# Reordering VectorE's routing pieces and ScalarE's squares in the last attention heads

### Which function is being tuned?

```python
scores = q @ k.T / sqrt(64) + cum[:, None] - cum[None, :]      # causal, cum = cumsum(log(clip(f)))
attn = exp(scores - max); attn /= attn.sum() + 1e-9
x = (attn @ v), heads side by side                              # 2304 x 512
logits = normalize(x) @ normalize(expert_emb).T / tau
e = argmax(logits); gate = softmax(logits)[e]
y = gate * (relu(x @ w1[e]) @ w2[e])                            # w1 512 x 1024, w2 1024 x 512
h = y @ w_in; out = (relu(h) + log1p(exp(-abs(h)))) @ w_out     # w_in 512 x 2048, w_out 2048 x 512
```

### Which lines change?

Only orders change, and one sum is computed in two parts. On VectorE `early_routing` moves from behind the third and fourth piece of work of a step to a place ahead of the third maxima; `place` is cut in three (`offsets`, `positions`, `next_base`), which for group 1 go to steps 27, 28 (behind the copies) and 29; `square_sums(1)` moves to the front of step 27; the sum of the logits over 8 heads becomes a sum over 7 heads ahead of the eighth's normalization and one addition behind it. On ScalarE one square of a step goes behind the first exponentials and the rest, with the load of an expert's first chunk, behind the last copy; norms and exps of the routing come one step earlier. On TensorE the rank matmuls go ahead of the second transposes.

```diff
-            SQUARES = {TAIL: range(0, 4), TAIL + 1: range(4, 7), TAIL + 2: range(7, 10), TAIL + H: range(10, 13), TAIL + H + 1: range(13, 15)}
+            SQUARES = {TAIL: range(1, 4), TAIL + 1: range(5, 8), TAIL + 2: range(9, 10), TAIL + H: range(11, 14)}
+            SQUARE = {TAIL: 0, TAIL + 1: 4, TAIL + 2: 8, TAIL + H: 10, TAIL + H + 1: 14}
@@ def act_step
                 if has(h, 0, NH):
                     probs(h, s, [0])
+                if in_tail(h) and h in SQUARE:
+                    if h == TAIL:
+                        act.wait_ge(x_ready, 2 * H)
+                    if h == TAIL + H:
+                        act.wait_ge(x_ready, 3 * H)
+                    square_block(SQUARE[h])
...
+                if isinstance(h, int) and h in (21, 27):
+                    norms((h - TAIL) // H)
                 if isinstance(h, int) and h in (22, 28):
-                    norms((h - TAIL) // H)
-                if isinstance(h, int) and h in (23, 29):
                     exps((h - TAIL) // H)
                 if has(h, 0, NH - 2) and not (isinstance(h, int) and h == 0):
                     high_k(h + 2, s, (h + 2) // 2 if isinstance(h, int) else batch[0] * 4 + (s + 2) // 2)
-                if in_tail(h) and h < NH:
-                    if h == TAIL:
-                        act.wait_ge(x_ready, 2 * H)
-                    if h == TAIL + H:
-                        act.wait_ge(x_ready, 3 * H)
+                if has(h, 1, NH + 1):
+                    evac(h - 1, s - 1, 3)
+                if in_tail(h):
                     for j in SQUARES.get(h, []):
                         square_block(j)
-                    if h == 24:
-                        src, dst = expert_chunk(1, 0)
-                        act.dma_start(dst, src).then_inc(raw_loaded[0], 16)
+                if isinstance(h, int) and h == 24:
+                    src, dst = expert_chunk(1, 0)
+                    act.dma_start(dst, src).then_inc(raw_loaded[0], 16)
                 if not isinstance(h, int):
                     first_weights(batch[0], s - 2)
-                if has(h, 1, NH + 1):
-                    evac(h - 1, s - 1, 3)
@@ VectorE
+            def seven_heads(h):
+
+                first = (h - (H - 1)) * NB // H if isinstance(h, int) else loop_block(h)
+                dve.wait_ge(x_ready, h)
+                nv.tensor_reduce(batch_logits(h, first), lgh[:, 0:H - 1, :, :].rearrange("p h b e -> p b e h"),
+                                 AX.X, ALU.add).then_inc(lg_part, 1)
@@ normalize, the eighth head of a batch
+                    lg = batch_logits(h, first)
                     dve.wait_ge(x_ready, h + 1)
-                    nv.tensor_reduce(lg.rearrange("p e b -> p b e"), lgh[:, :, :, :].rearrange("p h b e -> p b e h"),
-                                     AX.X, ALU.add).then_inc(lg_sum, 1)
+                    dve.wait_ge(lg_part, turn_of(h) + 1)
+                    nv.tensor_tensor(lg, lg, lgh[:, H - 1, :, :], ALU.add).then_inc(lg_sum, 1)
@@ early_routing
                 if h == 27:
                     count_before(1)
+                    square_sums(1)
+                    offsets(1)
                 if h == 28:
-                    place(1)
                     shift(1)
                 if h == 29:
                     gate(1)
+                    next_base(1)
@@ dve_step
                     maxima(h, s, [0, 1])
                 if has(h, 1, NH + 1):
                     evac(h - 1, s - 1, 0)
+                if in_tail(h):
+                    early_routing(h)
...
-                if in_tail(h):
-                    early_routing(h)
+                if isinstance(h, int) and h == 28:
+                    positions(1)
+                if (s - 2) % H == H - 1 and not (isinstance(h, int) and not 2 <= h < NH):
+                    seven_heads(h - 2)
                 if has(h, 2, NH + 2):
                     normalize(h - 2, s - 2)
...
-                if isinstance(h, int) and h == 27:
-                    square_sums(1)
@@ pe_step
+                if st and h in RANKS:
+                    ranks(RANKS[h])
                 if turn:
                     transposes(h - 1, s - 1, 1)
...
-                if st and h in RANKS:
-                    ranks(RANKS[h])
```

More of the change, by code:

```diff
@@ L904, in evac, with turn_of, batch_logits @@
                 nv.tensor_copy(pT_sb[:, s % 2, a:b], bank(4, b - a)).then_inc(ptD, 1)
+            def turn_of(h):
+                return h // H if isinstance(h, int) else batch[0]
+            def batch_logits(h, first):
+                second = isinstance(h, int) and h >= 2 * H
+                lg = ROUTE[1]["lg"][:, :, :] if second else ROUTE[0]["lg"][:, :, bass.ds(first, NB)]
+                return lg.rearrange("p e b -> p b e")
+            def seven_heads(h):
[3 more added lines that the diff above has]
+                                 AX.X, ALU.add).then_inc(lg_part, 1)
             def normalize(h, s):
@@ L928, in normalize @@
                 if hh == H - 1 and not last:
+                    lg = batch_logits(h, first)
                     dve.wait_ge(x_ready, h + 1)
-                    second = isinstance(h, int) and h >= 2 * H
-                    lg = ROUTE[1]["lg"][:, :, :] if second else ROUTE[0]["lg"][:, :, bass.ds(first, NB)]
-                    nv.tensor_reduce(lg.rearrange("p e b -> p b e"), lgh[:, :, :, :].rearrange("p h b e -> p b e h"),
-                                     AX.X, ALU.add).then_inc(lg_sum, 1)
+                    dve.wait_ge(lg_part, turn_of(h) + 1)
+                    nv.tensor_tensor(lg, lg, lgh[:, H - 1, :, :], ALU.add).then_inc(lg_sum, 1)
                 elif last:
@@ L940, in normalize @@
                     else:
-                        dve.wait_ge(lg_part, 1)
+                        dve.wait_ge(lg_part, B)
                         nv.tensor_tensor(lg, lg, lgh[:, H - 1, :, :], ALU.add).then_inc(lg_sum, 1)
@@ L1020, in place, with offsets @@
             def place(g):
+                offsets(g)
+                positions(g)
+                next_base(g)
+            def offsets(g):
                 t, q = parts(g)
-                lo, hi = GROUP_BLOCKS[g]
                 first = t["before"][:, :, 0]
@@ L1027, in place, with positions @@
                 then(nv.tensor_tensor(t["a2"], t["a1"], over_b(q["adj"], g), ALU.add))
+            def positions(g):
+                t, q = parts(g)
+                lo, hi = GROUP_BLOCKS[g]
                 then(nv.tensor_tensor(t["a3"], t["a2"], t["oh"], ALU.mult))
@@ L1030, in place, with next_base @@
                 then(nv.tensor_copy(pos[:, lo:hi], q["posf"]))
-                then(nv.tensor_tensor(q["count"], t["run"][:, :, hi - lo - 1], first, ALU.subtract))
+            def next_base(g):
+                t, q = parts(g)
+                lo, hi = GROUP_BLOCKS[g]
+                then(nv.tensor_tensor(q["count"], t["run"][:, :, hi - lo - 1], t["before"][:, :, 0], ALU.subtract))
                 then(nv.tensor_tensor(q["base"], q["count"], region[:, :] if g == 0 else ROUTE[g - 1]["base"][:, :], ALU.add))
```

### What does the profiler show before the change?

The page is one execution under the profiler, slowest core; times in us unless marked ns, Lnnn a source line. Parts: engine busy times, 40 slices in busy tenths (PEclk is TensorE's granted clock), DMA queues, the critical chain, the costliest instruction groups (busy, mean ns, idle before and its releaser), DMA issues.

```text
span 953.5 us, 17188 instructions
## 1 busy us (share of the span) xinstructions
PE 928.8 (97%) x5380; PEld 829.2 (87%) x5381; DVE 541.9 (57%) x1403; ACT 404.2 (42%) x694; POOL 334.3 (35%) x275
## 2 busy tenths in 40 slices
PE   8899999979999999999999999999999999999997
PEld 5899999979887788888888889899898999899896
DVE  8577779959765645555565554444343443444433
ACT  7576778737444313013331533333333333333331
POOL 6365564343306867446877520100100100100101
PEclk9999999979999999999999999999999999999999
DMA  5865655565246665525676110000000100000000
GB/s 153 200 165 132 191 133 115 120 220 118 66 176 210 235 203 195 191 87 177 220 251 211 40 39 12 34 23 12 34 23 12 44 11 11 33 0 0 34 1 34
DMA packets 55917, 99.25 MB, mean 104 GB/s; under 512 B 23416, under 2 KB 23416, under 8 KB 55360
## 3 DMA queue, kind: packets, MB, share of 16 engines
q1 hardware_dynamic: 38368, 49.62, 19.1%
q10 hardware_dynamic: 14592, 39.59, 12.6%
q0 software_dynamic: 2912, 9.46, 2.7%
HBM read 80.88 MB, written 17.75 MB: 103 GB/s over the span
## 4 chain that ended last, share of the span: by engine, by line
PE 88%; DVE 4%; issue 2%; DMA 2%; ACT 1%; another core or an unknown queue 1%; SPq 1%; POOL 1%; POOLq 0%; DVEq 0%
PE ps L1648 21%; PE ps L1661 21%; PE ps L1589 11%; PE ps L1569 10%; PE ps L1410 10%; PE ps L1394 5%; PE ps L1371 4%; PE ps L1578 2%; PE ps L1427 1%; PE ps L1347 1%; PE ps L1518 1%; PE ps L1635 1%; PE ps L1551 1%; DMA vT_ring<-vT 1%
## 5 line engine op out<-in xcount | busy, mean ns | idle before, releaser
L1661 PE MATMUL ps<-W,ghl 128*128 128x512 f32 x864 | 215.3, 393 | 0.0
L556 POOL TENSOR_TENSOR W<-raw,W 128x512 fp32r<-128x512 f32 x144 | 181.5, 1301 | 84.3 <-ACT W L778 84.3
L1648 PE MATMUL ps<-yTh,W 128*128 128x384 f32 x768 | 197.6, 338 | 0.0
L1661 PEld LDWEIGHTS ps<-W,ghl 128*128 128x128 f32 x864 | 160.4, 188 | 30.4 <-issue 0.8
L1290 DVE SCALAR_TENSOR_TENSOR sp_a<-ps,sp_a 128x384 f32<-128x384 f32 x96 | 53.5, 557 | 207.7 <-ACT sp_a L812 207.7
L808 ACT ACTIVATE sp_a<-ps 128x384 f32<-128x384 f32 x96 | 47.3, 493 | 250.8 <-PE ps L1648 250.8
L594 POOL DMA_INDIRECT out<-out_sb,out_row x18 | 17.3, 964 | 377.6 <-DVE out_sb L1309 375.4
L1648 PEld LDWEIGHTS ps<-yTh,W 128*128 128x128 f32 x768 | 139.9, 188 | 6.9
L778 ACT CAST W<-raw 128x2048 fp32r<-128x2048 f32 x36 | 67.4, 1909 | 174.3 <-issue 57.2
L1410 PE MATMUL ps<-v_ring,pT_sb 128*128 128x100 f32 x960 | 130.0, 279 | 4.8 <-DVE lgh L925 3.2
L1648 PE MATMUL ps<-yTl,W 128*128 128x384 f32 x384 | 129.4, 337 | 0.0
(11 more groups left out here) (274 smaller groups left out, 1249.8 us busy)
## 6 DMA issues: line engine op xcount, KB each, us to landing
raw<-w ACTq DMA_DIRECT2D x25, 1024.0 KB, 5.4
qk_raw<-qkT SPq DMA_DIRECT2D x64, 288.0 KB
ys_dram<-y_sb SPq DMA_DIRECT2D x21, 256.5 KB, 5.3
x_raw<-xs_dram SPq DMA_DIRECT2D x19, 257.0 KB, 3.0
vT_ring<-vT SPq DMA_DIRECT2D x16, 288.0 KB, 4.5
v_ring<-v SPq DMA_DIRECT2D x32, 128.0 KB, 4.0
first_raw<-w ACTq DMA_DIRECT2D x4, 1024.0 KB, 5.8
raw<-w_in ACTq DMA_DIRECT2D x4, 1024.0 KB, 5.2
```

The source lines that it names most:

```text
L556: pool.tensor_tensor(wcols(par, 1, c)[:, p], RAW[c][:, p], wcols(par, 0, c)[:, p].bitcast(F32), ALU.subtract).then_inc(wl_done, 1)
L1648: ins = pe.matmul(bank(f_ % 2, GN), W[:, a:a + P], y[par][:, c, :], start=(m == 0), stop=(m == 3 * DC - 1))
L1661: ins = pe.matmul(bank(2 + k), ghl[:, (f_ + 2) % 4, part, k * P:k * P + P], W[:, a:a + DM], start=(f_ == 0 and m == 0), stop=(f_ == FC2 - ...
```

### What were the times without the change?

| what | value |
|---|---|
| median of 3 runs | 950.84 us (950.36 to 955.76) |
| the profiled execution's own time | 955.27 us |
| its span | 953.5 us |
| PE busy | 928.8 us (97%) |
| DVE busy | 541.9 us (57%) |
| ACT busy | 404.2 us (42%) |
| POOL busy | 334.3 us (35%) |
| chain that ended last, PE's share | 88% |

### Did it help?

New time over old: 0.9959, so close to no change.

| | before | changed |
|---|---|---|
| median | 953.26 us (20 runs) | 948.52 us (20 runs) |
| lowest | 949.96 us | 945.38 us |
| ratio, 95% interval | | 0.9959 [0.9944, 0.9974] |
| the profiled execution's own time | 955.27 us | 960.31 us |
| its span | 953.5 us | 958.5 us |

What follows compares the result with a forecast made beforehand. In heads 18 to 29 TensorE is nearly always busy and VectorE's routing pieces can hold it up; 950.8 - 1 (waits) - 0.8 (clock) = 949.0 us, 944.5 to 953 us in 8 of 10.

Steps and rivals of the forecast that it cites:

- The change removes no work from VectorE but the order: VectorE's group 1 placing: work only reordered, one block spread over three steps, about 1.3 us (shift) into slack ahead of last maxima.
- Most of the delay stays, 1 us of waits and 0.8 us of clock won: Heads 18 to 29: VectorE itself full, so delay mostly just spreads; gain 1 us of TensorE waits, 0.8 us of clock.
- The split sum, some 0.5 us behind the last head of a batch: VectorE's sum of logits: splitting takes some 0.5 us of 0.78 us from behind the last head of a batch.
- Squares bring nothing: ScalarE's reordered squares: no gain, since ScalarE isn't the limit.
- The hole at 200 us stays: VectorE's 7.21 us idle during scatters was expected to stay; chance 0.08 that the load falls behind it, closing it, about 8 us.
- The way to the other side, exponentials late by 2 us and 954 us,: Steps 26 to 28: last maxima 2 us later, exponentials late for next transposes, added clock drops, 954 us; slower by over 1%: 0.03.

### Why the prediction of a small gain was right, and where it missed

The kernel went from 953.26 to 948.52 us, ratio 0.9959 [0.9944, 0.9974], a gain of 3.9 us by the ratio and 4.7 us between the medians. 949.0 us had been forecast, as a gain of 1.8 us on 950.84. The direction fits; the gain is more than twice the sum, and its largest part comes from something that the prediction excluded. That the time itself came within 0.5 us is luck: the 950.84 us, a median of 3 runs, lay 2.4 us below the median of 20, about as much as the gain was forecast too small.

The main cause, 3.7 us in the traces, is that VectorE's small routing instructions no longer meet GpSimd's subtractions (of the rounded q and k from the full ones, two a head, 1.4 to 1.6 us each). The time of a head is taken below from VectorE's reciprocal for one head to that for the next; head h is normalized in step h + 2.

- **"The change removes no work from VectorE but the order": this step failed.** The 54 small VectorE instructions of the routing of groups 0 and 1 took 18.26 us before and 11.40 us changed. One with two inputs in SBUF that starts while GpSimd subtracts is held until GpSimd ends and shows as a long instruction, such as 1.20 us for a 128x40 comparison that takes 0.20 us in the changed kernel. The old place stood right behind the rounding of q that releases GpSimd. This is the main cause of the gain: heads 24 to 27, where group 1 is routed, fell from 33.81 to 30.07 us, and with GpSimd's subtractions cut to one column the old order also reached 30.02 us, while the same cut left the changed kernel at 30.00 us. The long pieces stood in the profile before: the prediction quoted the cast of 1.29 us as its work and didn't ask why 5 values a partition need so long.
- **The Trainium skill, "SBUF — State Buffer", section "Who interferes with whom"**, says that a VectorE instruction with two SBUF inputs contends with a GpSimd instruction that reads SBUF, that the later one blocks fully, and that a `tensor_reduce` doesn't contend on trn2. The traces agree: 0.56, 0.78 and 1.20 us for such two-input pieces, each ending within 0.1 us of GpSimd's, and 0.23 us for a reduction that started 0.02 us after a GpSimd subtraction.
- **Most of the delay stays, 1 us of waits and 0.8 us of clock won: too small.** The prediction had counted 1.7 us of TensorE's idle and 1.6 us of clock as lost around group 1's placing, and expected about half back. Heads 24 to 27 alone gave 3.7 us. TensorE's idle 1.66 us at 240 us went, and with it the drop of the granted clock to 0.68 behind it; at 240 to 250 us it is busy throughout at 1.00.
- **The split sum, some 0.5 us behind the last head of a batch: the size fits.** With the sum whole, the head behind each of the three batch ends took 0.4 to 0.5 us more; two other heads gave part of it back, and 0.6 us in all was left.
- **"Squares bring nothing": wrong.** With ScalarE's squares, casts and load ahead of its last copy again, VectorE's order kept, the kernel took 954.41 us, ratio 1.0027 [1.0004, 1.0050]. 1.1 us of that is the two casts of 1.9 us in the loop, which held heads 6 and 14 to 8.4 us instead of 7.8. The rest comes from a chain that only the new VectorE order makes: squares, last copy, product with v, rank matmuls, VectorE's counting, with 2.63 us of VectorE's wait for group 0 and 2.35 us for group 1, where the changed kernel has 0.2 us each. ScalarE is busy 42% and still orders the others.
- **The hole at 200 us stays: right.** Head 22 took 16.7 us before and 17.1 us changed. The load was issued inside the hole, at 201.43 us in place of 196.38, and with the load four steps later head 22 still took 17.07 us; the load had no part in it. That the scatters make the hole, as the prediction had it, remains likely and untested.
- **The way to the other side, exponentials late by 2 us and 954 us,** didn't come. But 1.6 us was given back at head 28, which took 9.85 us in place of 8.28 while the second batch of scatters ran: VectorE was idle there for 5.2 us, and 2.6 us before, both without a releaser in the trace. It came in every run with the new VectorE order (9.1 to 9.9 us) and not with the old one (8.2 to 8.5 us). Why the later work meets the scatters worse wasn't tried.

Added up over the heads: 1.3 us in the loop (1.1 the casts, 0.2 the sum), 1.9 us in heads 16 to 21, 3.7 us in heads 24 to 27, 0.3 us in heads 29 to 31, less 0.3 us at the hole and 1.6 us at head 28, makes 5.4 us in this pair of traces; the times give 3.9 us with an interval of 2.5 to 5.3. The 1.9 us of heads 16 to 21 need more than shorter pieces: with GpSimd's subtractions cut the old order gained only 0.3 us there, and the changed kernel lost at least 1.4 us there with either VectorE's pieces or ScalarE's squares put back. What is outside the heads differs by 1 to 3 us from one execution to the next, leaving out the changed kernel's long wait for a load.

### What carries over to other kernels?

An instruction that takes several times as long as others of its shape is a wait in disguise: look at what other engine's work ends at the same moment before counting it as work. Small VectorE pieces with two inputs in SBUF belong ahead of the VectorE instruction that releases GpSimd's long reads, not behind it; what it is worth depends on the place, 3.7 us in one stretch here and 0.3 us in another. When a piece that waits for another engine moves ahead, follow that wait back through every engine in between, since a little-used engine's order may now decide it.

### What did the runs show of the hardware?

- Besides two-input pieces, small single-source pieces were held too: the cast of 5 values a partition to uint32 took 1.29 us while GpSimd subtracted and 0.17 us clear of it, and a `tensor_scalar` of 10 values a partition 0.78 us and 0.16 us. Pieces with one of two inputs in PSUM were not: group 1's counting took 0.20 us a piece inside a subtraction that ran from 229.64 to 231.25 us.
- During the scatters VectorE, ScalarE and in part TensorE stood still together, VectorE for up to 9.5 us and ScalarE for up to 9.9 us, at a DMA share of 1.00, while GpSimd went on issuing scatters. The waits ended with semaphores that came long after the recorded end of the work they tell of: in the changed kernel the one for TensorE's product with v was raised at 205.67 us, though the last matmul of that product is recorded as ended at 196.38 us. Why they came late, no run here shows.
- The first block of instructions recorded on the instruction queue behind the hole starts at 209.4 us in the changed kernel, at 209.7 us before. The Trainium skill, "Runtime: NRT & Kernel Launch", section "Instruction fetch mechanics", says that each engine's instructions are fetched over a DMA queue of its own while it runs; whether that is what the full DMA engines held up, no run here shows. In the changed kernel the block before that one starts at 184.1 us, and VectorE ran again at 205.7 us, so no block is recorded at the moment when the hole ends.
